# Attention and two routed layers on one core: two semaphore waits at the first score tile of a head moved ahead of its first product

## The edit

At the first tile of a head (`t == 0`), before its first product, TensorE now waits for both parts of QLT (`qlt_out` at `2g + 2`) and for the copy KB. Before, it issued the KA x QHT product of the first half, then waited for KB and for the first part of QLT (`2g + 1`), and waited for the second part (`2g + 2`) between the two products of the second half. The products and their order are the same.

```diff
                 u = g % 2
                 if half == 0:
+                    if t == 0:
+                        pe.wait_ge(qlt_out, 2 * g + 2)
+                        pe.wait_ge(kb_in[u], 16 * nth(g))
                     wait(pe, exp_done, KT * g + t - 1)
                 o = PS[:, SB + 2 * ((KT * g + t) % 2) + half, 0:HQ]
                 cols = slice(half * HQ, (half + 1) * HQ)
                 nc.tensor.matmul(o, KA[g % 3][:, t * PN:(t + 1) * PN], QHT[g % 3][:, cols], start=True, stop=False)
-                if t == 0:
-                    if half == 0:
-                        pe.wait_ge(kb_in[u], 16 * nth(g))
-                    pe.wait_ge(qlt_out, 2 * g + half + 1)
                 last = nc.tensor.matmul(o, KB[u][:, t * PN:(t + 1) * PN], QLT[u][:, cols], start=False, stop=True)
```

## The program it belongs to

```python
def _attn_ref(q, k, v):
    factor = 2
    scale = 1.0 / np.sqrt(D)
    q_pool = q.reshape(B, H, S // factor, factor, D).mean(axis=3)
    scores = scale * np.matmul(q_pool, k.transpose(0, 1, 3, 2))
    scores = scores - np.max(scores, axis=-1, keepdims=True)
    attn = np.exp(scores)
    attn = attn / (np.sum(attn, axis=-1, keepdims=True) + 1e-09)
    return np.matmul(attn, v)

def reference(...):
    attn_out = _attn_ref(**attn_kwargs)            # B, H, S / 2, D
    x = attn_out.transpose(0, 2, 1, 3).reshape(B * S // 2, H * D)
    x = _moe_ref(x=x, **moe_kwargs)                # 8 experts, 512 -> 1024 -> 512
    return _moe2_ref(x=x, **moe2_kwargs)           # 8 experts again
```

## The kernel as it stood

| | |
|---|---|
| median of 3 runs | 1151.23 us (1150.72 to 1153.12) |
| profiled execution | 1153.12 us, its span 1151.4 us |
| mean granted clock of TensorE | 0.98 |
| TensorE busy | 1108.2 us, 96% of the span |
| VectorE, ScalarE, GpSimd busy | 740.1, 534.6, 454.2 us |
| L563, 576 products | 187.0 us busy |
| L568, 576 products | 171.1 us busy |
| heads | about 24 to 560 us of the span |

### Profiler output for the unedited kernel

One profiled execution on the slowest core, in us unless ns is written; L12 is line 12 of the kernel. 1 busy time (PEld: TensorE's weight loads), 2 busy tenths in 40 slices (PEclk: granted clock), 3 DMA queues, 4 the chain that ended last, 5 costly groups with the idle time before them and its releaser, 6 DMA issues.

```text
span 1151.4 us, 22128 instructions
## 1 busy us (share of the span) xinstructions
PE 1108.2 (96%) x7821; PEld 934.3 (81%) x7821; DVE 740.1 (64%) x1706; ACT 534.6 (46%) x945; POOL 454.2 (39%) x339
## 2 busy tenths in 40 slices
PE   7999999999999999999779999999699999999996
PEld 6777777777777777777578999988689999999995
DVE  7766667786778777787336777676545556555641
ACT  3566655555555555554224444444143533453420
POOL 0768877677876777767610000000000000000000
PEclk8999999999999999999899999999889999999998
DMA  5262225223322223211549214265492372141100
GB/s 129 65 227 73 62 73 146 62 73 87 89 78 77 75 76 101 72 42 32 188 154 352 78 37 175 96 243 210 170 339 88 144 285 90 41 170 37 46 10 15
DMA packets 74398, 132.61 MB, mean 115 GB/s; under 512 B 11040, under 2 KB 29472, under 8 KB 74320
## 3 DMA queue, kind: packets, MB, share of 16 engines
q10 hardware_dynamic: 26240, 69.22, 16.5%
q1 hardware_dynamic: 43424, 50.58, 16.4%
q0 software_dynamic: 4656, 11.79, 2.9%
HBM read 106.12 MB, written 19.24 MB: 109 GB/s over the span
## 4 chain that ended last, share of the span: by engine, by line
PE 87%; DVE 5%; issue 2%; DMA 2%; POOL 2%; DVEq 0%; ACT 0%; ACTq 0%; SPq 0%; POOLq 0%
PE PS L733 21%; PE PS L584 13%; PE PS L553 9%; PE PS L501 8%; PE PS L563 7%; PE PS L568 7%; PE PS L750 6%; PE PS L746 6%; PE PS L747 6%; PE PS L621 1%; DVE W2L L1140 1%; PE PS L597 1%; PE PS L765 1%; PE PS L612 1%; POOL arena_a L443 1%
## 5 line engine op out<-in xcount | busy, mean ns | idle before, releaser
L443 POOL TENSOR_TENSOR arena_a<-arena_a,arena_p 128x576 f32<-128x576 f32 x224 | 334.2, 1492 | 91.9 <-ACT arena_p L849 72.8
L1036 DVE TENSOR_REDUCE mx<-PS 128x1 f32<-128x384 f32 (+1 forms) x480 | 246.8, 551 | 114.5 <-PE PS L553 110.7
L733 PE MATMUL PS<-moe,W 128*128 128x128 f32 x2432 | 281.3, 277 | 2.4 <-ACT moe L935 2.4
L733 PEld LDWEIGHTS PS<-moe,W 128*128 128x128 f32 x2432 | 278.4, 193 | 4.8 <-ACT moe L935 3.0
L849 ACT ACTIVATE arena_p<-PS 128x576 f32<-128x576 f32 x288 | 187.6, 653 | 144.4 <-PE PS L568 143.0
L563 PE MATMUL PS<-QHT,KA 128*128 128x288 f32 x576 | 187.0, 329 | 0.0
L553 PE MATMUL PS<-KA,QHT 128*128 128x384 f32 (+1 forms) x480 | 176.2, 368 | 1.8 <-DVE mx L1036 1.8
L568 PE MATMUL PS<-QLT,KB 65*128 65x288 f32 x576 | 171.1, 301 | 0.3 <-ACT QLT L860 0.3
L821 ACT CAST W2H<-W2R 128x1024 fp32r<-128x1024 f32 x148 | 144.3, 1048 | 52.0 <-PE PS L750 41.2
L1140 DVE TENSOR_TENSOR W2L<-W2R,W2H 128x1024 fp32r<-128x1024 f32 x144 | 166.4, 1218 | 0.0
L584 PE MATMUL PS<-arena_p,arena_a 128*64 128x288 f32 x1152 | 160.5, 414 | 0.0
(11 more groups left out here) (174 smaller groups left out, 1174.7 us busy)
## 6 DMA issues: line engine op xcount, KB each, us to landing
W<-in_moe_w ACTq DMA_DIRECT2D x16, 2048.0 KB, 14.6
W2R<-in_moe_w ACTq DMA_DIRECT2D x16, 2048.0 KB
moe<-xs SPq DMA_DIRECT2D x40, 258.0 KB, 2.7
arena_a<-in_k SPq DMA_DIRECT2D x32, 288.0 KB, 2.9
arena_a<-in_v SPq DMA_DIRECT2D x32, 288.0 KB, 2.7
KB<-KA SPq DMA_DIRECT2D x32, 288.0 KB, 3.1
arena_a<-in_q SPq DMA_DIRECT2D x32, 256.0 KB, 3.2
xs<-padrow SPq DMA_DIRECT2D x8, 258.0 KB, 3.3
```

The costliest lines, as they stand in the source:

```text
L443: nc.gpsimd.tensor_tensor(Acc[u], Acc[u], P[u][:, t, :], ALU.add).then_inc(acc_step, 1)
L733: last = nc.tensor.matmul(PS[:, HB + f // 4, (f % 4) * PN:(f % 4 + 1) * PN], W1[s][:, d, f * PN:(f + 1) * PN], xT[:, d, :], start=(d == 0) ...
L1036: vec.reduce_max(mx3[0:n, t, c:c + 1], PS[0:n, MXB + b % 2, 0:KB_], AX.X).then_inc(pr_max, 1)
```

## Forecast, written ahead of the run

TensorE, busy throughout 280 to 400 us, was taken to set the pace; 0.43 us lost per head over 31 to 32 heads made 13.3 to 13.8 us, forecasting 1164.6 us, range 1160.5 to 1168.0.

## Measured

Change in run time: +0.65%.

The changed kernel took 1158.80 us (median of its runs, 1156.89 to 1159.61) against 1151.15 us before in the same comparison: a ratio of 1.0065, 95% interval 1.0048 to 1.0082, so 5.5 to 9.4 us slower. Its profiled execution took 1157.24 us, with a span of 1155.5 us and a granted clock of 0.983.

A forecast was written before the change was run, and what follows sets the result against it.

The forecast's parts named there:

- the wait for KB: Ahead of a new head's first product: the KB copy is issued a head earlier, so waiting for it adds nothing.
- 0.43 us lost per head: At the change of head: L553 starts at 310.69 instead of 310.26; over 31 to 32 heads, 13.3 to 13.8 us.
- The 0.24 and the 0.14: After the new head's first load: second product starts 0.24 us behind it, the next product, L553, about 0.14 later.
- The first copy takes 0.394 us: ScalarE's first QLT copy, begun at 309.44, ends at 309.83; the load waiting for it begins 0.19 us later.
- The same latency behind the second copy: The L563 load follows the second copy's end, 310.12, by 0.19 us, so begins at 310.31 instead of 309.64.
- Nothing comes back there: Second half of a head's first tile: its old wait for the second copy was already fulfilled, so removing it gains nothing.
- A stall put into its stream is lost, unless it replaces another one.: TensorE, busy for the whole 120 us from 280 to 400 us, loses any added stall that replaces no other.
- 6.0 us ahead of the second product: Old wait of the second product's load for the first QLT copy, 0.18 us, 31 times; the change removes it.
- The granted clock stays at 1.00: From 280 to 400 us: the clock should stay at 1.00, the new stall being some 0.5 us once in 17.
- The strongest way to the other side: Inside the head, VectorE's and GpSimd's chains hold TensorE up and absorb the shift: about 1151 us; chance of the same 0.05.

## Looking back

### Why the prediction was wrong

The direction and the main mechanism were right: a stall put into TensorE's stream, behind the second copy of QLT, is lost. The size was almost double: 1164.6 us with a range from 1160.5 were forecast, 13.4 us more than before, and 1158.8 us came, 7.65 us more.

**The main cause.** The change puts two products, KA x QHT and KB x QLT of a head's first half, behind the end of the second of ScalarE's two copies that make QLT, the low parts of the queries with the negated maxima. Before, one of them was issued ahead of both copies and the other behind the first. TensorE is the engine that sets the pace there, so the loss stays: from the old head's last product to the new head's second half it took 0.88 us before and 1.09 us after, 0.21 us at each of 31 changes of head, 6.5 us of the measured 7.65. Over all 31 places of the traces the sum is the same, 26.7 us before and 33.2 us after. Three kernels bear it out. With KB (the DMA's copy of K's high part) and the first of the two copies alone waited for ahead of the first product, the time was that of the kernel before (ratio 0.9998), so neither the wait for KB, which the prediction put at nothing, nor a wait ahead of that product costs by itself. With the wait for both copies between the two products, so that only one product was moved, it was 3.3 us slower. With all as in the change it was 7.65 us slower (interval 5.5 to 9.4).

**"0.43 us lost per head", times 31 to 32, 13.3 to 13.8 us.** This is the step that failed. It places the load of the new head's first product behind the second copy's end (the copies' span, and the latency of 0.19 us seen behind the first copy), adds 0.24 and 0.14 us for the products up to L553, the row maxima's first product, and compares that with the place of L553 before. The 0.24 and the 0.14 came out as assumed (313.34 to 313.58 to 313.72). The rest made it 0.22 us too large, in three pieces:

- *The first copy takes 0.394 us.* That was the median over 64 copies of two shapes, 32 with 384 columns and 32 with 192, and is the time of neither. The timeline of the kernel before, cut at the start of the pair, has the copy of 384 columns alone at 0.47 us:

```profile
309.44 0.47 ACT L860 CAST QLT<-PS 65x384 fp32r<-65x384 f32 x1
```

So the first copy ended 0.08 us later than assumed, at 309.91, and the wait that seemed to take 0.19 us behind it took 0.11. The whole span of the pair, 0.68 us, was read rightly. The excess of 0.08 us was then added behind the second copy: 2.5 us of the forecast.
- *The same latency behind the second copy.* In the changed kernel the load follows the copy's end by 0.05 us (312.61 + 0.68 to 313.34), not 0.11. The order of the waits decides: with the wait for the copies put last, behind those for KB and for the exponentials, as it stood last in the kernel before, the load came 0.06 us later. That is 1.9 us of the forecast.
- *"Nothing comes back there."* This was said of the second half's own wait for the second copy, and that wait was met: the second copy ended at 310.12, and the load behind that wait began at 310.52. But ahead of it stood a third wait for the same copy, in front of the row maxima's products (`prior`), and to that one the sum gave no term. The price was read at the first of these products, L553: 0.62 us behind the old head's last product before and 0.91 us after, 0.29 us. But the product behind it lost only 0.21. In the kernel before L553's load stood until 310.23, 0.11 us behind the end of the second copy, because `prior` waits for both copies before it writes the PSUM banks they read, and the next product followed L553 by 0.26 instead of 0.18 us. The change did not add the wait for the second copy to the path, it moved it forward by two products. With the first of `prior`'s products waiting for the first copy alone, L553's load came at 0.49 instead of 0.59 us and the next product 0.18 us behind L553, and the kernel before gained 2.5 us; the same edit gained nothing in the changed kernel. The wait stands in the source, in the function whose products follow right behind the changed ones, and the prediction leaves it out. This is 0.08 us a head, 2.5 us.

Together 0.08 + 0.06 + 0.08 = 0.22 us, and 0.43 - 0.22 is the measured 0.21.

**"A stall put into its stream is lost, unless it replaces another one."** Right, and the decisive sentence. One such other stall the prediction had: 6.0 us ahead of the second product. The one ahead of L553 had no row, because TensorE was still working off a product when its load was held up, so it counts as busy throughout. By the Trainium skill ("Perfetto Trace Analysis", section "Tensor Engine Instruction (MATMUL, LD_WEIGHTS)") the end of a matmul in the profile is estimated from the instruction's size and a delay of the SBUF, and not observed. The trace agrees as far as it can: products that run for 0.29 us by their rows start 0.13 us apart. A stall of 0.1 us therefore shows here in the distance between starts, and in no idle time.

**The waits taken from between the products.** The prediction gave them no price, and that was right: 512 more waits of that kind, all met, left the time at 0.9998.

**The granted clock stays at 1.00.** Right: 1.00 in the stretch from 280 to 400 us both before and after, with a stall of 0.23 us by the products' rows and 0.47 by the loads' at each change of head.

**The strongest way to the other side**, that the chains of VectorE and GpSimd hide the shift, did not happen. Nothing later in the head absorbed it: the last products of the attention came 6.4 us later, 31 times 0.21. What did make the loss smaller was another wait of TensorE for the same copies, worth 2.5 us.

### What to carry to other kernels

Before you price a wait that is moved, look for every other wait on the same semaphore in the stream behind it: the price is the work that changes sides of the event, not the length of the wait. Read the price at the first place from which both streams run alike, not at the first instruction that is late. And take durations by shape: a median over two shapes is the time of neither.

### What the runs showed of the hardware

- Waits that were already met cost TensorE nothing that could be measured here: 512 of them between products, ratio 0.9998 (0.9983 to 1.0012).
- The order of several waits ahead of one TensorE instruction mattered where the stream had run dry: with the wait that ends last placed first of three the load followed the copy's end by 0.05 us, placed last by 0.11. The same 0.05 us stands in the kernel with only the first copy's wait ahead of the product (310.05 + 0.47 to 310.57, its QLT wait also first), and 0.12 us where the QLT wait is the last one between the products (311.06 + 0.68 to 311.86). Why this is so was not tested, and the times alone don't separate the two orders (ratios 1.0065 and 1.0075, intervals overlapping).
